# The low parts of the next expert's weights: from VectorE to GpSimd, behind the gathers

### What is the reference?

```python
x = attention(q, k, v, i_gate, f_gate, o_gate)   # 3072 tokens x 320, gated linear attention
# routing: each of 8 experts gets 384 tokens, greedily by the largest logits
logits = x @ moe_w_gate
for e in range(8):
    h = np.maximum(x[mask_e] @ w1[e], 0.0)       # w1[e]: 320 x 1024
    out[mask_e] = h @ w2[e]                      # w2[e]: 1024 x 320
# a gated layer with shared weights on all tokens
gate = 1.0 / (1.0 + np.exp(-(out @ w_gate)))     # w_gate, w_val: 320 x 1536
result = (gate * (out @ w_val)) @ w_out          # w_out: 1536 x 320
```

### Which lines change?

GpSimd makes the six low parts of the next expert's weights, after it has issued the gathers and waited until they have landed, and before it scatters the rows of this pass. VectorE no longer makes them, other than those of the first expert, which stay as they were.

```diff
@@ VectorE, expert(p, more), step f
                 late(n)
                 n += 1
-                if more and 5 <= f < 5 + n_expert:
-                    split_lo(dve, r, f - 5)
                 product(p, f)
@@ GpSimd
         def expert(p, more):
             if more:
                 gather(p + 1)
+                landed = count_of(pool, 16 * TT * (p + 2))
+                pool.wait_ge(gathered, landed)
+                for n in range(n_expert):
+                    split_lo(pool, p + 1, n)
             scatter(p)
```

### What did one profiled run look like?

The page is one execution under the profiler, slowest core; times in us unless marked ns, Lnnn a source line. Parts: engine busy times, 40 slices in busy tenths (PEclk is TensorE's granted clock), DMA queues, the critical chain, the costliest instruction groups (busy, mean ns, idle before and its releaser), DMA issues.

```text
span 871.5 us, 17744 instructions
## 1 busy us (share of the span) xinstructions
PE 809.1 (93%) x6536; PEld 778.0 (89%) x6536; DVE 530.0 (61%) x1357; ACT 295.9 (34%) x554; POOL 133.0 (15%) x157
## 2 busy tenths in 40 slices
PE   2999999942699999999999999999999999999994
PEld 2999999941699999999999999999999999999994
DVE  6787878867657655755674576557646652652221
ACT  4455555421313421332243124213421432342221
POOL 4424343332001010101011001101010100101001
PEclk9999999955699999999999999999999999999998
DMA  6778887342302300310140013004101300320000
GB/s 115 144 156 173 172 164 161 76 122 79 117 1 74 100 23 21 108 46 23 48 123 15 8 50 122 23 3 124 45 23 48 118 13 17 102 71 24 1 1 23
DMA packets 135458, 62.63 MB, mean 72 GB/s; under 512 B 115120, under 2 KB 128688, under 8 KB 135408
## 3 DMA queue, kind: packets, MB, share of 16 engines
q1 hardware_dynamic: 132720, 53.31, 25.8%
q0 software_dynamic: 2688, 8.65, 2.7%
HBM read 52.90 MB, written 9.04 MB: 71 GB/s over the span
## 4 chain that ended last, share of the span: by engine, by line
PE 89%; DVE 5%; DMA 1%; issue 1%; ACT 1%; SPq 1%; POOL 1%; ACTq 0%; DVEq 0%; POOLq 0%
PE ps L1249 42%; PE psOut L1295 14%; PE ps L1272 12%; PE psI L473 4%; PE psR L1208 4%; PE psS L462 3%; PE psT L444 2%; PE psJ L479 2%; PE psX L504 2%; PE psE L454 1%; PE psU L489 1%; PE psX L498 1%; PE psR L1237 1%; DMA shared<-x_dram,idx 1%; PE psR L1226 1%
## 5 line engine op out<-in xcount | busy, mean ns | idle before, releaser
L1249 PE MATMUL ps<-x_hi,Wgv 128*128 128x384 f32 x960 | 266.0, 342 | 0.2
L1249 PE MATMUL ps<-x_lo,Wgv 128*128 128x384 f32 x576 | 193.8, 336 | 0.0
L1249 PEld LDWEIGHTS ps<-x_hi,Wgv 128*128 128x128 f32 x960 | 175.2, 188 | 0.9 <-DVE x_lo L966 0.9
L1295 PE MATMUL psOut<-Wo,h_hi 128*128 128x320 f32 x576 | 127.8, 308 | 0.0
L1106 ACT ACTIVATE h_hi<-ps 128x384 fp32r<-128x384 f32 x96 | 47.2, 492 | 185.9 <-DVE ps L973 185.9
L1249 PEld LDWEIGHTS ps<-x_lo,Wgv 128*128 128x128 f32 x576 | 108.3, 188 | 0.0
L1272 PE MATMUL ps<-h_hi,W 128*128 128x384 f32 x384 | 105.1, 344 | 0.0
L1295 PEld LDWEIGHTS psOut<-Wo,h_hi 128*128 128x128 f32 x576 | 99.0, 188 | 0.0
L1249 PE MATMUL ps<-x_hi,W 128*128 128x384 f32 x320 | 90.0, 346 | 0.5 <-DVE x_lo L957 0.5
L1295 PE MATMUL psOut<-Wo,h_lo 128*128 128x320 f32 x288 | 88.9, 309 | 0.0
L973 DVE TENSOR_TENSOR ps<-prod,ps 128x384 f32<-128x384 f32 x96 | 53.8, 561 | 44.9 <-PE ps L1249 42.2
(11 more groups left out here) (187 smaller groups left out, 1235.9 us busy)
## 6 DMA issues: line engine op xcount, KB each, us to landing
raw<-in_moe_w_dram SPq DMA_DIRECT2D x16, 512.0 KB, 4.0
raw<-in_moe_w_dram SPq DMA_DIRECT2D x16, 480.0 KB, 3.6
raw<-in_moe_w_dram SPq DMA_DIRECT2D x16, 256.0 KB, 3.8
q_raw<-in_q_dram SPq DMA_DIRECT2D x24, 160.0 KB, 2.8
k_raw<-in_k_dram SPq DMA_DIRECT2D x24, 160.0 KB, 3.4
v_aug<-in_v_dram SPq DMA_DIRECT2D x24, 160.0 KB, 3.5
o_raw<-in_o_gate_dram SPq DMA_DIRECT2D x24, 160.0 KB, 3.6
x_dram<-x_sb SPq DMA_DIRECT2D x24, 160.0 KB, 2.3
```

Of the source, the lines that this page charges most:

```text
L1249: ins = pe.matmul(out_ap, parts(w, cols), x[:, a, :], start=(k == 0), stop=(k == len(passes) - 1))
L1295: ins = pe.matmul(psOut[t][:, 0:DM], x[:, PS + s, cols], Wo[:, f, w, :], start=(f == 0 and n == 0), stop=(f == M2 - 1 and n == 2))
```

### How fast was the old version?

| | |
|---|---|
| time, median of 3 runs | 876.18 us (875.91 to 876.71) |
| profiled execution: its time, its span | 873.39 us, 871.5 us |
| TensorE (PE) busy | 809.1 us, 93% |
| VectorE (DVE) busy | 530.0 us, 61% |
| ScalarE (ACT) busy | 295.9 us, 34% |
| GpSimd (POOL) busy | 133.0 us, 15% |
| chain that ended last | PE 89%, DVE 5%, all others 1% or less |

### What was expected?

TensorE was taken as the bound in the expert stage, busy 80.00 of 80 us; about 6 us of shift in each of seven passes, 42 us, added to 876 us gave 918 us, range 897 to 934.

### What happened to the run time?

The kernel now needs 3.7% more time.

The change makes the kernel slower: 907.68 us (906.51 to 910.81, 4 runs) against 876.04 us for the kernel before, beside it on the same chip; the ratio is 1.0371, 95% interval 1.0344 to 1.0398. The medians differ by 31.6 us.

What follows compares the result with a forecast made beforehand.

Steps and rivals of the forecast that it cites:

- The first low part: Next expert's first weight piece, made on GpSimd behind the landed gathers: ends near 370.4, 9.5 us later than before.
- VectorE's freed time: Expert stage: 1.23 us freed on VectorE per low part buys nothing by itself, as TensorE is busy 80.00 of 80 us.
- The chain from raw buffer to second transposition: Late low parts delay loads of pieces 2 and 4, ScalarE's copies and the x low part (384.8); TensorE shifts about 6 us.
- The term that was mis-sized: GpSimd's three gathers before its low parts: last issued at 363.29, landing 4.7 us later by the median, about 368.0.
- GpSimd's low part: GpSimd's subtraction for one weight piece: 2.4 us estimated for 1024 columns, from 2.21 us for 960.
- The terms of the forecast from the first low part to the x low part: Loads of pieces 2 and 4, their copies, low part 2, first x block's copy and low part: from 370.4 to about 384.8.
- the wait on TensorE: At TensorE's second transposition for the next expert, waiting for the x low part: a shift of about 6 us per expert.
- The 42 us of waits: TensorE's shift over the seven passes that prepare a next expert: 7 x 6 = 42 us.
- The clock: Whether TensorE's clock falls in the gaps: named as a main uncertainty, no size given.
- The way to no loss that was named: Gathers land soon, loads come faster, ScalarE's wait stays within two buffered gate blocks' slack: 876 us; chance of same 0.07.
- The strongest rival explanation: Posed for the experiments: GpSimd's slow subtractions hold up VectorE and the products; about 902 us in the first; no chance given.

### Why was the prediction right, and where its sizes were off?

The change gave the low parts of the next expert's six weight pieces to GpSimd, behind its gathers. It was forecast to cost 42 us (876 to 918, range 897 to 934); it cost 31.6 us (907.68 against 876.04, ratio 1.0371, interval 1.0344 to 1.0398).

**What it cost by.** The first low part comes 7.6 us later, counted from the first gather's start (9.5 us were forecast): the load that it releases goes out 8.5 us after the first gather (375.37 against 366.88), where it went out 0.9 us after it before (361.08 against 360.18). As the six pieces share two raw buffers, that delays the loads of pieces 2 and 4. ScalarE, which works in program order, stands 5.84 us for the one and 2.97 us for the other, with the first x part behind the second, and TensorE's second transposition of the next expert's tokens waits for that x part: 22.7 us in seven passes, 2.7 to 3.9 us each. The timeline of the changed kernel shows the chain, and three runs show that it is the cause. With the first low part alone given back to VectorE the kernel took 874.73 us; with the first made on GpSimd ahead of the gathers, and the others without waiting for them to land, 874.6 us; with the lateness kept and only ScalarE's order turned, x part before weights, 877.03 us. The kernel before took 875.67 us beside them.

**That VectorE's freed time would buy nothing: right.** TensorE was busy for 80.00 of 80 us before; in the run with all six on GpSimd and no wait on TensorE, the time was the old one within the interval (ratio 0.997 to 1.0017). VectorE had 29 us less to do over the whole execution of the change (500.6 against 530.0 us), and none of it shows in the time.

**The chain from raw buffer to second transposition: right in every link, long by about 2 us.** The forecast had the x low part ready 24.6 us after the first gather's start (384.8 against 360.18); it was ready after 22.6 us (389.44 against 366.88). The term that was mis-sized is the gathers: the last was taken to start 3.1 us after the first and to land 4.7 us after that; in the changed kernel it started 2.5 us after the first and landed in 3.1 us by the median. Both figures had been read from a trace in which VectorE's low parts ran beside the gathers, and the loads that these release (at 361.08 and 364.54) went out meanwhile; the change takes both out of the gathers' time. In the kernel before, the first and the third gather of the same pass took 1.53 and 1.84 us beside VectorE's low parts and the second 0.96 us; in the changed kernel each gather of the seven passes takes 0.94 to 0.98 us; with VectorE making the first low part alone, only the first gather is long again (1.51 us), and the median landing is 3.8 us. So the subtraction lengthens the gather beside it; how much of the later landing is due to it and how much to the loads was not separated. GpSimd's low part was estimated at 2.4 us and took 2.40. The terms of the forecast from the first low part to the x low part (two loads, two copies, a low part and the x part) add up to about 13.8 us, where it counts 14.4; measured were 14.2, so this slip stood for the hand-overs between engines and did little.

So the wait on TensorE was forecast as about 6 us per pass; it was 3.85 us in the pass counted above (the second) and 3.2 us on average (22.7 / 7), as in the other passes the second transposition started 21.6 to 22.5 us after the first gather instead of 22.6, and in the last of them it was due about 1 us later anyway. The 42 us of waits were thus nearly twice the 22.7 measured. That the total came out nearer than that is partly luck: the clock, which the sum left out, added to the loss.

**The clock was named as a risk and not priced; it cost nearly a quarter of the loss.** In five of the seven passes, after waits of 2.94 to 3.85 us, the transposition behind the wait took 0.90 us instead of 0.49; in the second pass the granted clock was 1.00 until 389, 0.50 from 390 to 392 (the lower of its two levels, 1.2 instead of 2.4 GHz) and 1.00 again from 393. There, from the second transposition to the third took 5.89 us (389.49 to 395.38) where it took 4.48 us before (378.78 to 383.26): 1.4 us more. In the other four it was 1.3 to 1.6 us more, 7.2 us in all five. In the two passes that waited 2.77 and 2.70 us the granted clock stayed at 1.00, the transposition took 0.52 us and this stretch 4.45 us. The waits and the 7.2 us come to 29.9 us; from the first gather to the last scatter the profiled execution is 30.6 us longer than before (679.6 against 649.0 us). What the rest of the 31.6 us between the medians is was not settled. The Trainium skill ("TensorE: Matmul & The Clock Gate", section "HAM oscillation — how this bites in real kernels") describes the same pattern, waits between groups of matmuls after each of which the next group starts at half clock and pays half of the slow stretch; the 1.4 us that the slow stretch of about 3 us (389.5 to 392.5) cost here agrees with that.

**The way to no loss that was named did not happen.** It needed gathers that land soon after issue and ScalarE's wait within the slack; the gathers did land sooner than forecast; but a first low part after 8.3 us instead of 0.7 (about 375.2 and 360.85, from the first gather's start) was still past the slack. The slack was 2.4 us in the kernel before (x low part ready at 376.39, second transposition at 378.78), and the x low part came about 6.4 us later against the first gather's start (22.6 instead of 16.2 us). With the first low part alone back on VectorE ScalarE waits 1.03 us for piece 4, and only 0.3 us reaches TensorE in all passes.

**The strongest rival explanation, that GpSimd's slower work holds VectorE up and so the products: real, and without cost here.** The search product stretches from 0.36 to 2.50 us in every kernel that has GpSimd at its subtractions then; in the run with all six on GpSimd it delays a gate product as well, and TensorE waits for nothing.

### What carries over to other kernels?

Before moving work to an idle engine, ask what its completion releases, not only what it costs: here a subtraction on nobody's critical path freed a buffer, and a copy in another engine's queue stood behind that buffer's next load, in front of work that the bound engine needed. Moving the piece that releases something ahead of a long wait, or turning the order in the queue that it blocks so that what the bound engine needs comes first, gave back all or nearly all of the loss. A duration read from the old trace can itself be a product of the work that is moved: the gathers were longer beside the very subtractions that the change moved.

### What did the runs show of the hardware?

Beside a GpSimd subtraction VectorE's small operation on two SBUF operands does not just run slower, it lasts until a GpSimd instruction ends: in the changed kernel one started at 375.38 us and took 2.51 us (0.36 us alone), so it ended at 377.89, just behind GpSimd's pair of subtractions (372.73 + 4.95 = 377.68); the one before it ended at 375.35 (373.76 + 1.59), just behind the first of the pair (about 375.2, half of the 4.95 us). Products with an operand in PSUM (L973) kept their 0.56 us in all kernels. The Trainium skill ("SBUF — State Buffer", section "Who interferes with whom") says that VectorE with two SBUF inputs contends with a GpSimd instruction that reads SBUF, that the side which issues first gets the shared ports for its whole instruction, and that the other blocks; the 0.36 and 2.51 us agree. It works both ways here: in the kernel before, gathers of GpSimd took 1.53 and 1.84 us beside VectorE's subtractions and 0.96 us without.

GpSimd needs about twice as long as VectorE for the same subtraction: 2.40 us against 1.23 us for 1024 columns. The Trainium skill ("GPSIMD Engine Reference", section "3.1 Elementwise — side-by-side cycle accounting") gives a ratio of 1.96 for an addition of 2048 columns; the ratio here, 1.95, agrees.

What the wait for the landing costs by itself, with the first low part still behind the gathers, wasn't tried and stays open.
